# Attention probabilities transposed in groups of two and four instead of three and three, in an attention and mixture-of-experts kernel

### Which function is being tuned?

```python
mask = q_bucket[:, :, :, None] == k_bucket[:, :, None, :]
scores = np.where(mask, scale * np.matmul(q, k.transpose(0, 1, 3, 2)), -1e9)
attn = np.exp(scores - scores.max(-1, keepdims=True))
attn_out = np.matmul(attn / (attn.sum(-1, keepdims=True) + 1e-9), v)   # (2, 8, 768, 64)
x = attn_out.transpose(0, 2, 1, 3).reshape(1536, 512)
# 8 experts; every token goes to the one with the largest logit, up to a capacity of 384
h = np.maximum(np.einsum('ecd,edf->ecf', disp, w1), 0.0)
y = np.einsum('ecf,efd->ecd', h, w2)
out[i] = gate_w[i] * y[expert_idx[i], pos[i]]      # for the tokens kept
```

### Which lines change?

A constant K0 = 2 takes the place of JH = 3 as the number of blocks in the first bank. The first bank now holds blocks 0 and 1, the second blocks 2 to 5. VectorE's copy is 128x256 elements and ScalarE's is 128x512. The products with the values wait for ScalarE's copy before block 2 instead of before block 3. The number of transposes, of copies and of semaphore operations is what it was.

```diff
+    K0 = 2
...
-                act.activation(probsT[:, j // JH, h, JH:J, (j % JH) * P:(j % JH + 1) * P],
-                               pT_ps[1][:, 0:HALF].rearrange("p (a c) -> p a c", a=JH),
+                act.activation(probsT[:, j // JH, h, K0:J, (j % JH) * P:(j % JH + 1) * P],
+                               pT_ps[1][:, 0:(J - K0) * P].rearrange("p (a c) -> p a c", a=J - K0),
                                ACT.Copy).then_inc(s.pT1_copied, 1)
...
-                ve.tensor_copy(probsT[:, j // JH, h, 0:JH, (j % JH) * P:(j % JH + 1) * P],
-                               pT_ps[0][:, 0:HALF].rearrange("p (a c) -> p a c", a=JH)).then_inc(s.pT0_copied, 1)
+                ve.tensor_copy(probsT[:, j // JH, h, 0:K0, (j % JH) * P:(j % JH + 1) * P],
+                               pT_ps[0][:, 0:K0 * P].rearrange("p (a c) -> p a c", a=K0)).then_inc(s.pT0_copied, 1)
...
-                    for a in range(JH):
-                        kt = bank_n * JH + a
+                    for a in range((K0, J - K0)[bank_n]):
+                        kt = bank_n * K0 + a
                         last = pe.transpose(pT_ps[bank_n][:, a * P:(a + 1) * P],
                                             probs[:, t % NP, kt * P:(kt + 1) * P], ident[:])
...
-                if kt == JH:
+                if kt == K0:
                     pe.wait_ge(s.pT1_copied, i * TILES + (half + 1) * J)
```

### Where does the old version spend its time?

The page is one execution under the profiler, slowest core; times in us unless marked ns, Lnnn a source line. Parts: engine busy times, 40 slices in busy tenths (PEclk is TensorE's granted clock), DMA queues, the critical chain, the costliest instruction groups (busy, mean ns, idle before and its releaser), DMA issues.

```text
span 482.2 us, 8673 instructions
## 1 busy us (share of the span) xinstructions
PE 451.5 (94%) x2922; PEld 350.8 (73%) x2923; DVE 339.9 (70%) x705; ACT 265.0 (55%) x555; POOL 67.9 (14%) x81
## 2 busy tenths in 40 slices
PE   5789999999999999989998679999999999999994
PEld 2566677677766767757765339898989898989983
DVE  4697777777777787797785747676868585858540
ACT  3575756666665665665664416464637373737330
POOL 7110202002011030110220320001010101010101
PEclk9899999999999999999999899999999999999998
DMA  6866477756776699546452162939293938374200
GB/s 137 192 136 155 94 150 225 163 143 186 169 230 138 144 346 198 169 95 151 167 181 94 66 211 117 324 109 355 84 352 99 334 106 326 128 295 147 106 0 30
DMA packets 58676, 82.62 MB, mean 171 GB/s; under 512 B 29351, under 2 KB 32407, under 8 KB 58648
## 3 DMA queue, kind: packets, MB, share of 16 engines
q1 hardware_dynamic: 54552, 75.56, 54.6%
q0 software_dynamic: 2240, 6.31, 3.4%
q10 hardware_dynamic: 1856, 0.40, 0.4%
HBM read 47.24 MB, written 16.81 MB: 133 GB/s over the span
## 4 chain that ended last, share of the span: by engine, by line
PE 82%; DVE 7%; DMA 4%; ACT 3%; issue 2%; POOL 1%; ACTq 0%; SPq 0%; POOLq 0%; DVEq 0%
PE score_ps L1106 19%; PE score_ps L1121 19%; PE pv_ps L983 13%; PE score_ps L955 12%; PE pT_ps L968 12%; DVE one_negmax L674 2%; ACT probs L482 2%; PE prep_ps L1000 1%; PE prep_ps L898 1%; PE pT_ps L1091 1%; DMA hi_mask<-split 1%; PE prep_ps L1001 1%; DVE probsT L687 1%; DVE split L641 1%; PE prep_ps L919 1%
## 5 line engine op out<-in xcount | busy, mean ns | idle before, releaser
L674 DVE TENSOR_REDUCE one_negmax<-score_ps 128x1 f32<-128x768 f32 x96 | 91.2, 950 | 15.5 <-PE score_ps L955 15.1
L482 ACT ACTIVATE probs<-score_ps,exp_coef 128x768 f32<-128x768 f32 x96 | 95.5, 994 | 5.7 <-DVE exp_coef L677 4.9
L494 ACT ACTIVATE probsT<-pT_ps 128x384 f32<-128x384 f32 x96 | 47.4, 494 | 82.6 <-PE pT_ps L968 82.6
L968 PEld LDWEIGHTS pT_ps<-ident,probs 128*128 128x128 f32 x576 | 65.1, 141 | 34.6 <-issue 25.0
L968 PE MATMUL pT_ps<-ident,probs 128*128 128x128 f32 x576 | 81.9, 279 | 4.6 <-DVE probsT L687 4.6
L983 PE MATMUL pv_ps<-probsT,v_in 128*64 128x384 f32 x384 | 72.5, 499 | 0.7 <-ACT xT_half L502 0.7
L687 DVE COPY probsT<-pT_ps 128x384 f32<-128x384 f32 x96 | 53.1, 553 | 22.9 <-PE pT_ps L968 22.2
L955 PE MATMUL score_ps<-hi_mask 128*128 128x384 f32 x192 | 58.0, 383 | 5.1 <-DMA hi_mask<-split 2.7
L577 ACT ACTIVATE w_hi<-w_raw 128x512 fp32r<-128x512 f32 x64 | 40.0, 624 | 35.1 <-PE score_ps L1121 35.1
L406 POOL TENSOR_TENSOR whole<-split 128x384 f32<-128x384 f32 x28 | 28.1, 1005 | 171.7 <-DVE split L641 171.7
L1121 PE MATMUL score_ps<-w_hi,h_hi 128*128 128x512 f32 x128 | 51.0, 399 | 0.0
(11 more groups left out here) (129 smaller groups left out, 597.5 us busy)
## 6 DMA issues: line engine op xcount, KB each, us to landing
w_raw<-in_moe_w SPq DMA_DIRECT2D x16, 2048.0 KB, 8.5
lo_hi<-split SPq DMA_DIRECT2D x30, 384.0 KB, 6.5
dispatch<-zero_row SPq DMA_DIRECT2D x6, 1028.0 KB, 6.1
hi_mask<-split SPq DMA_DIRECT2D x15, 384.0 KB, 6.8
slots<-dispatch SPq DMA_DIRECT2D x8, 514.0 KB, 3.7
q_in<-in_q SPq DMA_DIRECT2D x32, 96.0 KB, 2.9
v_in<-in_v SPq DMA_DIRECT2D x8, 384.0 KB, 3.6
out_moe<-zero_row SPq DMA_DIRECT2D x6, 512.0 KB, 6.5
```

Of the source, the lines that this page charges most:

```text
L482: act.activation(probs[:, t % NP, :].rearrange("p (a c) -> p a c", a=2), score_ps[t % 2][:, :, 0:HALF], ACT.Exp, bias=exp_coef[:, t, 1:2], ...
L494: act.activation(probsT[:, j // JH, h, JH:J, (j % JH) * P:(j % JH + 1) * P], pT_ps[1][:, 0:HALF].rearrange("p (a c) -> p a c", a=JH), ACT. ...
L674: ve.tensor_reduce(one_negmax[:, t, 1:2], score_ps[t % 2][:, :, 0:HALF], AX.XY, ALU.max, negate=True).then_inc(s.max_done, 1)
L968: last = pe.transpose(pT_ps[bank_n][:, a * P:(a + 1) * P], probs[:, t % NP, kt * P:(kt + 1) * P], ident[:])
```

### What were the times without the change?

| quantity | before |
|---|---|
| time, median of 3 runs | 484.49 us (483.71 to 485.18) |
| the profiled execution's own time | 484.08 us |
| its span in the trace | 482.2 us |
| TensorE matmul (PE) busy | 451.5 us, 94% of the span |
| VectorE (DVE) busy | 339.9 us, 70% |
| ScalarE (ACT) busy | 265.0 us, 55% |
| PE's share of the chain that ended last | 82% |
| transposes of the probabilities (L968) | 21.7 us to 262.1 us from the start |

### What was expected?

TensorE was taken to bound the kernel where the change acts. A gain of 1.3 to 1.8 us behind VectorE's copy against 0.9 us of cost left about 0.6 us in favour: 484.0 us, range 482.3 to 485.6 us.

### What happened to the run time?

New time over old: 1.0041, so close to no change.

The changed kernel took 485.66 us (median of 20 runs, 484.40 to 489.39) against 483.92 us for the kernel before (median of 20 runs measured beside it). The ratio is 1.0041, 95% interval 1.0024 to 1.0058: slower by about 2.0 us, 1.2 to 2.8 us.

What follows compares the result with a forecast made beforehand.

Steps and rivals of the forecast that it cites:

- no change as the likeliest case: Whole kernel: time within 0.3% of the kernel before, chance 0.60.
- The new durations: Copies per tile: ScalarE's 512 columns about 0.60 us, 0.11 us more; VectorE's 256 about 0.42 us, 0.13 us less.
- The cost in one place: Scores waiting 0.2 us for an exponential right behind ScalarE's copy: each wait grows by about 0.11 us.
- the count of places: Scores waiting for an exponential: 8 places, 0.9 us of cost in all.
- The gain: Tiles where TensorE idles behind VectorE's copy, and neighbours: about 0.13 us each in 10 to 14 tiles, 1.3 to 1.8 us.
- The sum: Whole kernel: gain behind VectorE's copy less cost at the exponentials, about 0.6 us in favour, 0.1% of the time.
- the strongest way to end slower: Later exponentials pushed late in some 24 tiles, 0.11 us each, 2.6 us, less 0.6 us from VectorE: 486.5 us.
- any slowdown of over 0.3%: Whole kernel: slower than the kernel before by over 0.3%, chance 0.18.
- a remaining slack: TensorE ahead of later exponentials: slack that longer ScalarE copies might exceed in two or three tiles of every pair.

### Why was the prediction wrong?

It forecast 484.0 us with a range up to 485.6 us, and no change as the likeliest case; the kernel took 485.66 us, 1.0041 times the kernel before, about 2.0 us more.

**The main cause.** ScalarE's copy of the transposed probabilities grew from 494 to 601 ns, and in three of the twelve tiles of a pair it stands on the chain that TensorE waits for: the transposes end, ScalarE copies, ScalarE goes on to the exponential or to a copy that prepares the next pair's queries and keys and that VectorE takes further, and TensorE's next step starts. There each longer copy delays TensorE by 0.10 to 0.12 us, 0.32 us in a pair (30.85 to 31.17 us). With the longer copy in these three tiles alone the kernel took 485.94 us, 1.0045 times the kernel before; with it in the nine others alone 483.38 us, 0.9996 times. With VectorE copying two blocks and the transposes grouped as in the changed kernel, but ScalarE's copy kept at 494 ns (one block left uncopied), it took 483.02 us, 0.9981 times.

**The new durations were right.** The forecast was 0.60 us for ScalarE's copy and 0.42 us for VectorE's; the trace has 601 and 421 ns. The Trainium skill, on the page "ScalarE: Activation LUTs", under "What ACT_TABLE_LOAD costs", gives 0.833 ns an element for ScalarE; the trace agrees, with 107 ns for 128 elements, 0.84 ns.

**The cost in one place was right, the count of places was wrong.** The prediction took the eight places in which the matmuls were recorded as idle before the scores, waiting for the exponential, and gave each 0.11 us: 0.9 us. Each did grow by about 0.11 us, in the middle of attention from 0.24 to 0.35 us. One of the eight lay in the first pair, five were tile 5 of the second to the sixth pair, and two lay in the last pair. But the changed kernel's trace has 21 such places after the first pair, the steps to tiles 1, 3 and 5 in each of seven pairs, and every one grew by 0.10 to 0.12 us. Seven times 0.32 us is 2.2 us, and attention lost 2.1 us from its first exponential to its last when only these tiles had the longer copy. This is the step that failed: it read places without slack off the recorded idle time of the matmuls. Ahead of tile 1 no idle time was recorded for the matmuls, while the weight load there was idle, 0.17 us before and 0.28 us after. Ahead of tile 3, where transposes wait for VectorE's part of the preparation, in the middle of attention neither row had idle time recorded before the change, and there was no slack either: their weight load starts 0.05 us behind VectorE's end in both kernels, and from ScalarE's copy to it the time went from 1.52 to 1.62 us.

The Trainium skill says on its opening page, "Trainium Kernel Development and Optimization", under "Performance Expectations", that matmul busy time is a bad metric for how close a kernel is to roofline, because matmuls are pipelined, and that the share of peak matmul work (MFU) and the weight loads' busy share are the good ones. That matmul busy time misleads shows here in another way: it was 29.76 of 30 us while three places in a pair had no slack. The weight loads' busy time didn't show the loss either, 20.97 us before and 21.09 us after in the same 30 us. The idle time ahead of single weight loads gave one more of the three places away; for the other the starts in order had to be followed from VectorE's result to TensorE's next load.

**The gain was real and too small.** The prediction gave VectorE's shorter copy 1.3 to 1.8 us, in the tiles where TensorE waits for VectorE's copy and their neighbours. With ScalarE's copy kept at 494 ns, the ratio of 0.9981 is 0.9 us of gain (0.1 to 1.7 us). In the steady part it brings next to nothing, since the pair then takes 30.82 us against 30.85; VectorE's idle time before the maxima grows instead, from 15.5 to 23.8 us over the whole run with the full change. In the seventh pair, where VectorE has extra work, it brings 0.4 us (32.78 to 32.36 us).

**The sum.** The forecast set 0.9 us of cost against 1.3 to 1.8 us of gain. The runs had 2.2 us of cost and, by the whole runs, 0.9 us of gain (0.1 to 1.7 us), which makes 1.3 us, at the low end of the measured 1.2 to 2.8 us. In the traces, from the second pair to the last tile of attention, the cost less the seventh pair's 0.4 us is 1.8 us, and the changed kernel took 1.91 us more there (215.61 against 213.70 us). What the first pair gains isn't resolved. The prediction named nearly this case as the strongest way to end slower, "two or three tiles of every pair, 0.11 us each in some 24 tiles", at 486.5 us, and gave 0.18 to any slowdown of over 0.3%. It had TensorE use up a remaining slack there; the traces show that none was left in these three places.

### What carries over to other kernels?

When work moves from one engine to another, the totals don't decide. Here 12.7 us left VectorE and 10.3 us came to ScalarE, and the kernel became slower. Ask in which iterations each copy lies between TensorE's last result and its next permission to start. Look there for the receiving engine being idle just ahead of its copy, released by TensorE, and for a dependent TensorE instruction that starts a fixed time later; such a place has no slack, whether or not the matmul row shows idle time. Then count them per repeating unit, and compare start to start over one unit, which here resolves a few hundredths of a microsecond where whole runs differ by one microsecond or more.

### What did the runs show of the hardware that was not expected?

The steady part of attention repeats almost exactly: with ScalarE's shorter copy in the three critical tiles, the pair took 30.85, 30.84 and 30.82 us in three different kernels, and with the longer copy there 31.17 and 31.16 us in two. The scatter of whole runs of the kernel before, 482.30 to 485.57 us in 20, probably arises largely outside it: the profiles show differing first tiles and a differing remainder after attention. Only one execution of each kernel was traced, so this isn't shown.
